# Attention scores in 64-by-64 weights instead of 64-by-128, and q, k and v loads issued at most three ahead

**Profile.** The page is one execution under the profiler, slowest core; times in us unless marked ns, Lnnn a source line. Parts: engine busy times, 40 slices in busy tenths (PEclk is TensorE's granted clock), DMA queues, the critical chain, the costliest instruction groups (busy, mean ns, idle before and its releaser), DMA issues.

```text
span 527.2 us, 8854 instructions
## 1 busy us (share of the span) xinstructions
PE 513.4 (97%) x2980; PEld 423.9 (80%) x2981; DVE 274.0 (52%) x452; ACT 199.6 (38%) x322; POOL 71.9 (14%) x80
## 2 busy tenths in 40 slices
PE   8999999999999999999999999999999999999994
PEld 7888888888878888887888887778888888778883
DVE  7766544443422222244566465837574948882331
ACT  1445444433322222244343343117263648752120
POOL 7860000000000000000000200311212222211000
PEclk9999999999999999999999999999999999999997
DMA  8982423221300000271232426244655647930000
GB/s 335 398 295 77 144 81 107 93 65 43 133 1 0 2 0 1 75 284 40 84 117 84 156 79 242 79 140 152 239 186 206 235 168 246 360 136 27 20 20 2
DMA packets 27220, 67.89 MB, mean 129 GB/s; under 512 B 3184, under 2 KB 3312, under 8 KB 27188
## 3 DMA queue, kind: packets, MB, share of 16 engines
q1 hardware_dynamic: 24404, 59.33, 31.8%
q0 software_dynamic: 2640, 7.61, 4.1%
q10 hardware_dynamic: 144, 0.52, 0.3%
HBM read 59.05 MB, written 9.44 MB: 130 GB/s over the span
## 4 chain that ended last, share of the span: by engine, by line
PE 93%; DVE 3%; issue 1%; DVEq 1%; DMA 1%; POOL 0%; ACT 0%; POOLq 0%
PE bank L1141 25%; PE bank L1226 25%; PE bank L1315 17%; PE bank L1302 15%; PE bank L1115 5%; PE bank L1189 2%; PE bank L1126 2%; PE bank L1179 1%; PE bank L1201 1%; DVE wexp L1079 1%; PE bank L1249 1%; DMA lam_sb<-in_lam 1%; DVE sc L744 0%; DVE dmask L729 0%; DVE h2T L953 0%
## 5 line engine op out<-in xcount | busy, mean ns | idle before, releaser
L1141 PE MATMUL bank<-x,win 128*128 128x512 f32 x576 | 139.5, 392 | 0.0
L1226 PE MATMUL bank<-wout,hsplit 128*128 128x512 f32 x576 | 137.4, 389 | 0.0
L1141 PEld LDWEIGHTS bank<-x,win 128*128 128x128 f32 x576 | 107.1, 188 | 23.9 <-issue 2.0
L1226 PEld LDWEIGHTS bank<-wout,hsplit 128*128 128x128 f32 x576 | 108.1, 188 | 22.4
L1315 PE MATMUL bank<-wexp,h2T 128*128 (+1 forms) x384 | 96.4, 399 | 2.4 <-DVE h2T L953 2.4
L1302 PE MATMUL bank<-wexp,xsT 128*128 (+1 forms) x384 | 94.9, 395 | 0.7 <-DVE xsT L895 0.7
L1302 PEld LDWEIGHTS bank<-wexp,xsT 128*128 128x128 f32 x384 | 70.6, 188 | 15.0 <-DVE xsT L895 1.1
L1315 PEld LDWEIGHTS bank<-wexp,h2T 128*128 128x128 f32 x384 | 69.8, 188 | 15.6 <-issue 2.9
L910 DVE TENSOR_TENSOR hsplit<-sq_h,hsplit 128x512 fp32r<-128x512 f32 x48 | 33.2, 692 | 78.8 <-ACT hsplit L621 78.6
L905 DVE TENSOR_TENSOR sq_h<-bank,relu_h 128x512 f32<-128x512 f32 x48 | 33.1, 690 | 58.6 <-ACT relu_h L612 58.6
L621 ACT CAST hsplit<-sq_h 128x512 fp32r<-128x512 f32 x48 | 29.8, 621 | 87.7 <-PE bank L1226 81.6
(11 more groups left out here) (179 smaller groups left out, 377.0 us busy)
## 6 DMA issues: line engine op xcount, KB each, us to landing
raw_e<-in_moe_w SPq DMA_DIRECT2D x64, 512.0 KB, 4.6
kv_n<-in_kv_rows SPq DMA_DIRECT2D x12, 512.0 KB, 6.2
qk_t<-in_qk_cols SPq DMA_DIRECT2D x11, 512.0 KB, 6.4
raw_in<-in_moe_w_in SPq DMA_DIRECT2D x16, 256.0 KB, 2.9
raw_out<-in_moe_w_out SPq DMA_DIRECT2D x16, 256.0 KB, 2.6
x_rows<-y_sb SPq DMA_DIRECT2D x12, 256.0 KB, 2.7
x_early<-y_sb SPq DMA_DIRECT2D x8, 256.0 KB, 2.9
qk_t<-in_qk_cols ACTq DMA_DIRECT2D x1, 512.0 KB, 3.5
```

Of the source, the lines that this page charges most:

```text
L1141: last = nc.tensor.matmul(bank[kt % 2][:, :], win[:, kt, a, j, :], x[:, blk, c, j, :], start=(j == 0 and (a, c) == THREE[0]), stop=(j == J ...
L1226: last = nc.tensor.matmul(bank[4 + r][:, :], hsplit[:, kt % 2, a, r * P:(r + 1) * P], wout[:, kt, c, :], start=(kt == 0 and (a, c) == THRE ...
```

**Old kernel.**

| | before |
|---|---|
| time, median of 3 runs | 528.84 us |
| time of the profiled execution | 528.89 us |
| its span | 527.2 us |
| TensorE matmul busy | 513.4 us (97%) |
| TensorE weight loads busy | 423.9 us (80%) |
| share of the chain that ended last: TensorE | 93% |
| of it, the score matmuls (L1126) | 2% |
| of it, the inter matmuls (L1179) | 1% |
| kv_n loads: count, size, median time to landing | 12, 512.0 KB, 6.2 us |
| qk_t loads by SyncE: count, size, median time to landing | 11, 512.0 KB, 6.4 us |

**Computes.**

```python
for b in range(nb):
    sl = slice(b * block, (b + 1) * block)
    qb, kb, vb = (q[:, :, sl], k[:, :, sl], v[:, :, sl])
    intra = np.einsum('bhic,bhjc->bhij', qb, kb) * Dmask[None]
    intra = np.einsum('bhij,bhjd->bhid', intra, vb)
    inter = np.einsum('bhid,bhde->bhie', qb * lam_pow[None], kv_state)
    out[:, :, sl] = intra + inter
    rev_pow = lam[:, None, None] ** (block - 1 - pos[None, :, None])
    kv_state = lam_block[None, :, None, None] * kv_state + np.einsum('bhsd,bhse->bhde', kb * rev_pow[None], vb)
```

**Change tried.** Each score matmul is split in two by keys. Its weights were 64 rows (one head's width) by 128 keys; now they are 64 by 64, and the two halves write the upper and the lower 64 partitions of the same bank. A unit has 16 score matmuls where it had 8, with the same 128 columns of q moving through each. In SyncE's order of loads, a load of q and k waits until the k and v of three units earlier have landed, and a load of k and v until its own unit's q and k have landed.

```diff
             def load_qk(n):
+                if n >= 3:
+                    sp.wait_ge(kv_in[(n - 3) % (U * B)], 16 * ((n - 3) // (U * B) + 1))
                 sp.dma_start(qk_t[:, n % (U * B)], qk_cols[n]).then_inc(qk_in[n % (U * B)], 16)
 
             def load_kv(n):
+                if n >= 1:
+                    sp.wait_ge(qk_in[n % (U * B)], 16 * (n // (U * B) + 1))
                 sp.dma_start(kv_n[:, n % (U * B)], kv_rows[n]).then_inc(kv_in[n % (U * B)], 16)
...
                 for g in range(PAIRS):
-                    for r in range(2):
-                        rows = slice(r * D, (r + 1) * D)
-                        last = nc.tensor.matmul(bank[score_bank(sl, r, first)][:, g * C:(g + 1) * C], qk_t[rows, sl, 1, g, :],
-                                                qk_t[rows, sl, 0, g, :], start=True, stop=True)
+                    for half in range(2):
+                        keys = slice(half * D, (half + 1) * D)
+                        for r in range(2):
+                            rows = slice(r * D, (r + 1) * D)
+                            last = nc.tensor.matmul(bank[score_bank(sl, r, first)][keys, g * C:(g + 1) * C],
+                                                    qk_t[rows, sl, 1, g, keys], qk_t[rows, sl, 0, g, :], start=True, stop=True)
                 last.then_inc(qk_ok, 1)
```

**Outcome.** Slower: a run takes 1.5% more time than it did.

The kernel takes 536.14 us with the change, against 528.84 before: a ratio of 1.0149, 95% interval 1.0138 to 1.0161, so 7.3 us slower. The forecast was 528.0 us, range 527.0 to 529.4.

A forecast was written before the change was run, and what follows sets the result against it. TensorE was taken to bound the attention from 13.46 us on, at 3.17 us a unit. Shorter score groups would save 0.06 to 0.16 us in each of nine or ten units, 0.6 to 1.5 us in all: 528.0 us, range 527.0 to 529.4.

The forecast's parts named there:

- should come near the same rate: Data loads during attention: three loads of 512 KB in flight nearly keep the 397 GB/s seen from 14 to 20 us.
- into a slack of about 3 us: Loads issued later do little harm: the fifth unit's kdec waits for its load until 18.81, is read at 23.05.
- The score group: TensorE, each attention unit: 32 small instructions take 0.93 to 1.03 us instead of 1.09, saving 0.06 to 0.16 us.
- The prediction's rival: TensorE runs 64 small instructions slower, 37 ns a pair: score group 1.2 us, 0.11 more, kernel 529.9 us; slower: chance 0.16.

**Why the prediction was wrong.**

**The main cause: with three loads under way the queue no longer delivers in time.** The limit by itself, with the old scores, took 535.6 us against 528.9, 6.7 us more; the whole change took 536.1, 7.3 us more. With five loads under way instead of three the whole change took 531.8, the time of the small scores alone, and the rate from 14 to 20 us was 397 GB/s as before, where three gave 260 to 289 in four traces. The prediction had said that three loads of 512 KB in flight "should come near the same rate". That step failed. Three loads that land after a median of 5.1 us, as they did after the change, are 3 x 0.524 MB / 5.1 us = 308 GB/s, while a unit of 3.18 us wants two loads, 1.05 MB or 330 GB/s, and the shorter unit of 2.96 us 354 GB/s. A landing time near 3.8 us, the shortest of a k and v load in the trace before, would have made three loads enough, and nothing in that trace showed that three under way would land so soon.

**A slack was read at the wrong end of the chain.** The prediction said that later loads fall "into a slack of about 3 us", and looked at a single k and v load, whose product by GpSimd TensorE reads about 3 us after it is made. SyncE issues its list in order, and behind the last k and v load stand the first MLP weights. Before, ScalarE began to convert them 3.2 us ahead of the MLP, and 1.5 us were enough in the trace after, so there was a slack of about 1.7 us. It began 8.4 us later: the weights went out at 42.2 us instead of 33.6, landed at 48.1, and TensorE stood still for 3.9 us before the MLP; then its granted clock was 0.50, 1.2 GHz, for about 3 us, and the first 12 matmuls took 4.44 us instead of 2.95. With only those two weight loads moved ahead of the last k and v load the whole change took 529.9 us: 6.2 of the 7.3 us were gone, the pause 0.2 us, the clock full. Pause and clock account for 5.2 us of that in the traces; the rest lies in units mostly ahead of the move and is not shown to be its doing. With the old scores the same move gave back 3.6 of 6.7 us; there the last unit still waited 0.5 us for its k and v and the MLP 0.5 us for its weights, so the late weights are where the slow chain hurts most and not all that it costs.

**The score group came out as forecast, or better.** It went from 1.09 to 0.92 us (0.93 to 1.03 forecast), and a unit from 3.18 to 2.96 us; the remaining 0.05 us, which was not forecast, is the group behind it, the part of the output that comes from the state (0.60 to 0.55 us). The Trainium skill, page "TensorEngine Tiling (Array Packing)", section "Key Properties", says "Mode switching requires drain". The traces agree in direction: the score group and the next one now have the same form, and from the last start of the one to the first of the other it is about 0.1 us, where it was 0.2 before, when the forms differed (group length less busy time plus the 0.27 us of one matmul).

**The saving was lost in instruction loading, which the prediction had not priced.** The small scores with the loads left free took 531.7 us, 2.8 us slower than before, though each of eight units could save 0.22 us. Its trace has 4.5 us of holes, stretches in the middle of a group of matmuls in which TensorE stands still, each ending about 1 us after a 16,384-byte instruction load landed; the kernel with the old scores has such loads too, and no hole, limited data loads or free. When two more matmuls, whose result nobody reads, lengthened each unit to 4.17 us, which brings the pace back from 54 instructions per us to the 40 of the kernel before, seven units in a row ran without a hole. The prediction's rival had small instructions that run slowly in a row, 0.11 us a unit; in fact they run fast (0.92 us a score group) and then, by these signs, run out. The profile names no wait at a hole, so that last step is inferred. The Trainium skill, page "Runtime: NRT & Kernel Launch", section "Instruction fetch mechanics", describes instructions streamed in blocks of 16 KiB, 256 instructions, by a DMA queue while the engine executes, with a cost that is "mostly hidden". The size agrees with this trace; the hiding does not hold here, and the measurement decides.

**The two losses don't add.** The limit alone cost 6.7 us and the scores alone 2.8, together 7.3. A reading that fits is that, while TensorE waits for loads, its saving is worth little and its instructions arrive meanwhile. The holes were 4.5 us with free loads and 2.3 us, small waits included, with three under way and the MLP weights moved ahead, in one trace each. Why the limit lessens the holes was not tried by itself. That instruction loads are held up behind the data loads would fit, but their records don't bear it out: with the small scores and free loads they took 1.02 to 1.08 us while data came at 390 to 410 GB/s and 0.95 us when no data came. How long they had waited to start, the records don't show.

**What to carry to other kernels.**

Before limiting the loads under way, divide their bytes by the landing time seen at that depth and compare with what the consumer uses per us; a queue that looks full may need its depth. On an engine that issues loads in order, follow the list to its end, since what stands behind the last limited load inherits the whole delay, and a pause of TensorE can cost a second time through the clock. Splitting matmuls into smaller ones of equal streaming time doubles their instructions: look in a trace for holes in the middle of groups, and at the instruction loads before them, before counting on the shorter group.

**What the runs showed of the hardware that was not expected.**

The instruction holes above: 160 matmul and weight-load instructions in 2.96 us ran dry, 128 in 3.18 us never did, and 168 in 4.17 us did not either, in seven units in a row. That is 54 instructions per us against 40 and 40; where between them the limit lies was not measured.

A VectorE copy of 4 elements a row took 1.06 us before and 0.17 us after. Timeline of the kernel before, then of the kernel after:

```profile
10.06 1.06 POOL L468 TENSOR_TENSOR kdec<-kv_n,dmask 128x512 f32<-128x512 f32 x1 [0.55 <-DMA kv_n<-in_kv_rows]
10.09 1.06 DVE L735 COPY pow_one<-lam_sb 128x4 f32<-128x4 f32 x1
```

```profile
10.04 0.17 DVE L739 COPY pow_one<-lam_sb 128x4 f32<-128x4 f32 x1
...
10.64 1.68 POOL L472 TENSOR_TENSOR kdec<-kv_n,dmask 128x512 f32<-128x512 f32 x1 [1.17 <-DMA kv_n<-in_kv_rows]
```

Before, the copy lay beside a GpSimd product and ended with it; after, the product's load came later and both of VectorE's copies were done before it began. The product then ran beside VectorE's next instruction, a scan, and took 1.68 us where it took 1.06. VectorE copied the first state earlier, and the first state update that waits for it stood at 12.53 us instead of 13.46. So a later load gave back 0.93 us by letting VectorE's copies go first, which the later waits swallowed. In the traces of the other six kernels this update stood between 13.5 and 13.9 us; there the copy just ahead, 508 elements a row, lay beside the product and took 0.97 to 1.20 us instead of 0.41.
